# Carrying P1 into the bank of P6, P7 and P4 instead of into an SBUF tile

**Profiler page.** How to read it: one execution, slowest core, us unless ns; L and a number is a source line. 1 busy time by engine, 2 the same in 40 slices (tenths; PEclk the granted TensorE clock), 3 DMA queues, 4 the chain that set the end, 5 groups by cost and what they waited for, 6 DMA issues and landing times.

```text
span 786.3 us, 10140 instructions
## 1 busy us (share of the span) xinstructions
PE 776.8 (99%) x3934; PEld 642.1 (82%) x3934; DVE 434.4 (55%) x639; ACT 208.0 (26%) x292; POOL 430.7 (55%) x381
## 2 busy tenths in 40 slices
PE   9999999999999999999999999999998999999998
PEld 7888888888888888888888888888886788888887
DVE  6547874554554545445535445455479544636356
ACT  7432331221122212212222222122234222223110
POOL 8825485656557546565665475656667443342400
PEclk9999999999999999999999999999999999999999
DMA  9987211011110010310100111101000200100004
GB/s 328 329 291 235 79 57 54 0 54 55 41 53 28 28 54 1 93 55 0 54 28 27 54 41 55 53 1 53 29 26 3 78 23 5 54 27 1 0 1 161
DMA packets 26591, 51.31 MB, mean 65 GB/s; under 512 B 3112, under 2 KB 9008, under 8 KB 26544
## 3 DMA queue, kind: packets, MB, share of 16 engines
q1 hardware_dynamic: 26384, 50.64, 19.2%
q10 hardware_dynamic: 160, 0.02, 0.0%
HBM read 45.38 MB, written 5.28 MB: 64 GB/s over the span
## 4 chain that ended last, share of the span: by engine, by line
PE 94%; DVE 4%; issue 1%; POOL 1%; ACT 0%; ACTq 0%; DVEq 0%
PE banks L1303 41%; PE banks L1276 28%; PE banks L1286 15%; PE banks L1187 5%; PE banks L1199 1%; PE banks L1233 1%; PE banks L1223 1%; PE banks L1241 1%; DVE xs_l L804 0%; PE banks L1249 0%; DVE probs L862 0%; DVE qs L872 0%; PE banks L1164 0%; DVE acc L1005 0%; POOL w_l L516 0%
## 5 line engine op out<-in xcount | busy, mean ns | idle before, releaser
L1005 DVE TENSOR_TENSOR acc<-banks,acc 128x512 f32<-128x512 f32 x215 | 147.1, 690 | 148.3 <-PE banks L1303 135.5
L516 POOL TENSOR_TENSOR hl<-ring,hh 128x512 fp32r<-128x512 f32 x96 | 138.0, 1451 | 161.2 <-ACT hh L623 161.2
L623 ACT ACTIVATE hh<-ring 128x512 fp32r<-128x512 f32 x120 | 75.8, 632 | 404.1 <-DVE ring L981 345.3
L516 POOL TENSOR_TENSOR w_l<-up_raw,w_h 128x1024 fp32r<-128x1024 f32 x43 | 103.5, 2406 | 91.7 <-ACT w_h L623 91.7
L1303 PE MATMUL banks<-hh,d_h 128*128 128x512 f32 x384 | 149.4, 389 | 0.0
L1303 PE MATMUL banks<-hl,d_h 128*128 128x512 f32 x384 | 149.4, 389 | 0.0
L1303 PE MATMUL banks<-hh,d_l 128*128 128x512 f32 x384 | 149.4, 389 | 0.0
L1276 PE MATMUL banks<-xs_h,w_h 128*128 128x512 f32 x336 | 131.2, 391 | 3.9 <-DVE u L962 3.2
L1276 PE MATMUL banks<-xs_l,w_h 128*128 128x512 f32 x336 | 130.8, 389 | 0.0
L1276 PE MATMUL banks<-xs_h,w_l 128*128 128x512 f32 x336 | 130.8, 389 | 0.0
L1303 PEld LDWEIGHTS banks<-hh,d_l 128*128 128x128 f32 x384 | 72.1, 188 | 15.0
(11 more groups left out here) (133 smaller groups left out, 973.3 us busy)
## 6 DMA issues: line engine op xcount, KB each, us to landing
dn_raw<-in_moe_w SPq DMA_DIRECT2D x16, 512.0 KB, 3.3
up_raw<-in_moe_w SPq DMA_DIRECT2D x14, 512.0 KB, 3.3
w_raw<-in_w3T SPq DMA_DIRECT2D x16, 256.0 KB, 7.4
up_raw<-in_w SPq DMA_DIRECT2D x8, 512.0 KB, 3.3
pb<-route_scratch SPq DMA_DIRECT2D x12, 256.0 KB, 3.5
out<-acc SPq DMA_DIRECT2D x11, 256.0 KB, 2.1
wo_raw<-in_w_out SPq DMA_DIRECT2D x8, 256.0 KB, 6.9
chunk_w<-in_kT SPq DMA_DIRECT2D x8, 256.0 KB, 4.6
```

Source lines behind the costliest of these rows:

```text
L516: return tt(dst, whole, high.bitcast(F32), ALU.subtract)
L623: return nc.scalar.activation(dst, src, ACT.Copy)
L1005: tt(cols, group_bank(g), cols, ALU.add).then_inc(acc_done, 1)
```

**Timings so far.**

- time, median of 3 (lowest to highest): 787.13 us (786.87 to 787.39)
- profiled execution: its time, its span: 788.1 us, 786.3 us
- TensorE matmuls busy: 776.8 us (99%), 3934 matmuls
- VectorE busy: 434.4 us (55%), 639 instructions
- ScalarE busy: 208.0 us (26%), 292 instructions
- GpSimd busy: 430.7 us (55%), 381 instructions
- TensorE's waits for a u3 sum (L962): 3.2 us in 2 waits, the longest 1.6 us
- granted TensorE clock: 1.00 over the span
- the chain that ended last: TensorE, VectorE, issue, GpSimd: 94%, 4%, 1%, 1%

**Task.**

```python
# mixture of experts, E = 4, 512 -> 1024 -> 512
for e in range(E):
    h = np.maximum(x @ w1[e], 0.0)
    out += p[:, e:e + 1] * (h @ w2[e])
# projection
a = x @ w1
b = x @ w2
h = a * b @ w3
return (h @ w_out).astype(np.float32)
```

**Change tried.** ScalarE's `snapshot` writes P1 into bank_y instead of the SBUF tile `v1`. P6 then adds to what is in the bank (`start` is false) and waits for the copy. The copy waits for what P6 waited for before. u2, u3 and c21 are read from bank_y by a copy with no add; in the gated runs there is no c21 sum at all, and the gate reads bank_y. `c21_ready` is raised once that gate has finished. One matmul into bank_y, with `start` true, is added ahead of the first P1.

```diff
@@ -712,7 +712,9 @@
                 act.wait_ge(piece_done, made(w, "P1"))
                 if w > 0:
                     act.wait_ge(c21_ready, w)
-                copy(v1[:, :], bank_x).then_inc(v1_ready, 1)
+                else:
+                    act.wait_ge(probs_ready, 2 * NCH)
+                copy(bank_y, bank_x).then_inc(v1_ready, 1)
 
             def hidden_high(n):
                 Q, k = divmod(n, OUTS)
@@ -950,25 +952,24 @@
 
             def sum_u2(w):
                 dve.wait_ge(piece_done, made(w, "P6"))
-                dve.wait_ge(v1_ready, w + 1)
                 if w > 0:
                     dve.wait_ge(c12_ready, w)
-                tt(u2[:, :], v1[:, :], bank_y, ALU.add).then_inc(u2_ready, 1)
+                nc.vector.tensor_copy(u2[:, :], bank_y).then_inc(u2_ready, 1)
 
             def sum_u3(w):
                 dve.wait_ge(piece_done, made(w, "P7"))
                 if w > 0:
                     dve.wait_ge(c22_ready, w)
-                tt(u3[:, :], v1[:, :], bank_y, ALU.add).then_inc(u3_ready, 1)
+                nc.vector.tensor_copy(u3[:, :], bank_y).then_inc(u3_ready, 1)
 
             def sum_c22(w, dst):
                 dve.wait_ge(piece_done, made(w, "P5"))
                 dve.wait_ge(u3_ready, w + 1)
                 tt(dst, u3[:, :], bank_z, ALU.add).then_inc(c22_ready, 1)
 
-            def sum_c21(w, dst):
+            def copy_c21(w, dst):
                 dve.wait_ge(piece_done, made(w, "P4"))
-                tt(dst, v1[:, :], bank_y, ALU.add).then_inc(c21_ready, 1)
+                nc.vector.tensor_copy(dst, bank_y).then_inc(c21_ready, 1)
 
             def sum_c12(w, dst):
                 dve.wait_ge(piece_done, made(w, "P3"))
@@ -1025,10 +1026,11 @@
                     gate(n + 3, ring_at(n + 3))
 
                 def gate_c21():
+                    dve.wait_ge(piece_done, made(w, "P4"))
                     ring_free(n + 4)
-                    sum_c21(w, ring_at(n + 4))
-                    dve.wait_ge(c21_ready, w + 1)
-                    gate(n + 4, ring_at(n + 4))
+                    gate(n + 4, bank_y)
+                    dve.wait_ge(r_ready, n + 5)
+                    dve.sem_inc(c21_ready, 1)
 
                 def gate_c12():
                     ring_free(n + 5)
@@ -1109,7 +1111,7 @@
 
                     dve.wait_ge(h_lo, n)
                     sum_c22(w, a_tile[3])
-                    sum_c21(w, a_tile[1])
+                    copy_c21(w, a_tile[1])
                     sum_c12(w, a_tile[2])
                 else:
 
@@ -1133,10 +1135,11 @@
                     sum_c22(w, ring_at(n + 3))
                     dve.wait_ge(c22_ready, w + 1)
                     times(n + 3, ring_at(n + 3), a_tile[3])
+                    dve.wait_ge(piece_done, made(w, "P4"))
                     ring_free(n + 4)
-                    sum_c21(w, ring_at(n + 4))
-                    dve.wait_ge(c21_ready, w + 1)
-                    times(n + 4, ring_at(n + 4), a_tile[1])
+                    times(n + 4, bank_y, a_tile[1])
+                    dve.wait_ge(r_ready, n + 5)
+                    dve.sem_inc(c21_ready, 1)
                     hidden_low(n + 3)
                     ring_free(n + 5)
                     sum_c12(w, ring_at(n + 5))
@@ -1335,16 +1338,13 @@
 
             def p6(w):
 
-                if w > 0:
-                    pe.wait_ge(c21_ready, w)
-                else:
-                    pe.wait_ge(probs_ready, 2 * NCH)
+                pe.wait_ge(v1_ready, w + 1)
                 pe.wait_ge(ws_lo, w + 1)
                 if w in (0, NQ):
                     pe.wait_ge(t2_lo, 1 if w == 0 else 2)
                 if w == 0:
                     pe.wait_ge(tp_lo, 3)
-                product(bank_y, w % 2, S2, T2, True)
+                product(bank_y, w % 2, S2, T2, False)
 
             def ua(w):
                 u_free(w)
@@ -1400,6 +1400,10 @@
                 product(bank_z, w % 2, S4, B22, False)
 
 
+            pe.wait_ge(probs_ready, 2 * NCH)
+            pe.wait_ge(wa_lo, 1)
+            pe.wait_ge(b_lo, ST)
+            mm(bank_y, w_h[0][:, A11, 0:P], xs_h[:, B11, 0, :], start=True, stop=True)
             p1(0)
             ua(0)
             p2(0)
```

**Effect.** The edit hardly moved the run time (+0.46%).

The changed kernel takes 791.16 us (median of 5, 790.12 to 792.01) against 787.39 us (5 runs beside it, 786.87 to 788.02): ratio 1.0046, 95% interval 1.0031 to 1.006, so 3.8 us slower.

What follows compares the result with a forecast made beforehand. TensorE was taken to bound the kernel, its matmuls filling 776.8 of 786.3 us. 787.13 + 2.6 (wait in run 1) + 0.1 (run 17) + 0.23 (added matmul) = 790.1 us, range 789.0 to 791.6.

Steps and rivals of the forecast that it cites:

- The upper end: Top of the forecast range, 791.6 us: P6's wait for ScalarE's copy of P1 in run 1 costs the full 4.1 us.
- A VectorE pass saved is worth nothing by itself: Gated runs: one VectorE pass of about 0.69 us goes in each, worth nothing unless it ends a wait of TensorE.
- Only runs 1 and 17 have the wait open: Only there does P6 directly follow P1; in most runs two groups or Ua (2.72 us) hide the copy.
- The size of the wait in run 1: P6 waits for ScalarE's copy of P1: 4.1 us as it stood, 1.5 us sooner through VectorE, so 2.6 us.
- Run 17: P6 waits 0.85 us for the copy with hand-over; P4's 1.53 us wait for u3 swallows nearly all, 0.1 left.
- The added matmul: One matmul more on TensorE, ahead of the first P1, costs 0.23 us.

Runs made afterwards that it cites:

- run 0: No follow-up: one of the 16 expert runs inside each kernel; its c21 gate took 2.18 us before the change, 0.68 us after.
- run 16: No follow-up: one of the 24 runs inside each kernel; TensorE waits 1.6 us in it, before and after the change.

**Why the prediction was right, and where its sum was off.**

The changed kernel took 791.16 us against 787.39, 3.8 us more; 790.1 us had been forecast, 3.0 more, in a range of 789.0 to 791.6. Direction and mechanism were right. That the time fell into the range is in part luck: one term was missing, and the other was a little too large. The upper end, 791.6 us, was meant for the full wait of 4.1 us in run 1. With that wait put into the kernel before, and nothing else, 793.24 us were measured.

**The main cause.** P6 adds to the copy of P1 in the bank, so it waits until ScalarE has written it. In run 1 P6 stands right behind P1, and ScalarE, which works in order, makes the copy behind the last tile of run 0, for which it waits for VectorE's last gate (relu times a routing weight). TensorE stood still for 2.2 us there. In three of five executions the mean granted clock was then 0.998; in the one of them that was profiled TensorE ran at half the clock for about 3 us behind the wait, which cost 1.3 to 1.6 us more. With the twelve matmuls of Ua moved between P1 and P6 of run 1 alone, and the rest of the change kept, the kernel took 786.99 us, ratio 0.9999 (0.999 to 1.0008) to the kernel before. The same move in the kernel before took 787.09 us. So this one wait, and what follows from it, is the whole loss, to within the interval of 0.8 us.

**A VectorE pass saved is worth nothing by itself: right, but hardly tested.** VectorE has 20 instructions and 5.1 us less. From Ua of run 1 to P4 of run 16, through fifteen expert runs with one VectorE sum less each (that of c21, 0.69 us), TensorE's times in the two traces keep their distance of 3.68 us within 0.01. But in these fifteen runs VectorE was not done sooner either. The gate of c21 took 0.69 us out of SBUF before, as out of the bank now. The sum saved turned into idle time, since the c12 sum behind it waits for P3 (0.71 us in run 1). And the c12 gate, the last of the run, went from 1.05 to 1.80 us: at the end of run 1 it was done at 145.89 us against 141.46, 4.43 us later, where TensorE was 3.68 later. Why it got longer was not tested. Only in run 0, where the c21 gate took 2.18 us before, did the queue get shorter. The u steps cost 690 ns as copies out of the bank and 687 ns as adds.

**Only runs 1 and 17 have the wait open: right.** The profile names just two waits for the copy, of 2.2 and 0.67 us; where 2.72 us of other matmuls stand between P1 and P6 there is none.

**The size of the wait in run 1: 0.2 us too large.** 2.6 us had been estimated, 4.1 us less the 1.5 us by which VectorE would reach the last tile sooner. P6 began 2.37 us later than it could have, 2.21 of them idle. The estimate held back 0.7 us for the c12 gate, which still reads SBUF, and for P3, which must end first. But that gate took 1.24 us in run 0, little more than the 1.07 before, while the c21 gate took 0.68 us out of the bank, against 2.18 out of SBUF, and its sum of 0.68 us fell away. Counted from the start of run 0, the copy began 18.47 us in, against 20.20 (110.78 - 92.31 and 113.00 - 92.80), while the place where P6 could follow P1 hardly moved (109.05 - 92.31 = 16.74 against 109.51 - 92.80 = 16.71). With the new wait put into the kernel before, and nothing else changed, P6 waited 3.97 us, close to the 4.1 us of the sum, and the kernel took 793.24 us. So the lighter queue in run 0 was worth 1.8 us of the wait (3.97 - 2.21), not 1.5.

**The missing term: the clock.** The sum had no term for what TensorE does after a wait. In the changed kernel matmuls came every 0.427 us from about 112.7 to 115.7 us, in place of 0.227, which are the two levels of 1.2 and 2.4 GHz. From P6 to Ua of run 1 that made 11.29 us in place of 9.52. With eight matmuls of no use put into the wait TensorE stood still for 0.45 us only, P6 began at the same moment, the stretch took 9.66 us and the kernel 789.55 us, with a clock of 1.000 in all five executions. With the wait at 3.97 us the clock was below 1.000 in all five, and with the wait at 2.2 us in three of five, where the two others took 790.1 and 790.3 us. Waits of 1.6 us (in run 16, before and after) and of 1.5 us (in run 17, before) brought no such stretch of slow matmuls: the granted clock stayed at 1.00 there. The Trainium skill, "TensorE: Matmul & The Clock Gate", section "What's actually happening", describes a monitor that passes half or all of the clock's pulses by how busy TensorE has been of late. The traces agree, with these two spacings, and with the filled wait, behind which the full rate stayed.

With the measured terms the loss is 2.37 (the wait, with the hand-over) + 1.77 (the slow stretch) + 0.23 (the added matmul) - 0.20 (run 0) - 0.32 (run 17) = 3.85 us; 3.8 us were measured. The forecast had 2.6 + 0.1 + 0.23.

**Run 17: right, and a little better.** 0.85 us of wait was expected, with the hand-over, nearly all of it taken up by a later wait for u3. P6 waited 0.67 us (0.83 with the hand-over), and P4 waited 0.25 us in place of 1.53. TensorE even won 0.32 us, since the chain on ScalarE and GpSimd behind the copy got shorter: GpSimd's fourth sum of weights (line 568) took 0.74 us there, against 1.06 before. It overlapped VectorE's `hl` rounding by 0.46 us before and by 0.27 after, which is a likely reason, but was not tested.

**The added matmul: right in size.** 0.23 us expected and found (0.34 us from its start to the next, but the first matmul of P1, which took 0.34 as the first in the row, now takes 0.23), and 0.20 us of it were made good in run 0, most of it in two short gaps that the kernel before has there. The Trainium skill, "PSUM — Partial Sum Buffer", section "The four PSUM rules", says that a matmul without the start flag adds to what another engine wrote only where an earlier matmul has marked the place, which would be what this matmul is for. No run here left it out.

**What to carry to other kernels.**

When a copy moves from beside TensorE's path onto it (the accumulator is seeded, in place of added to later), list every place where the consumer follows its producer with no other matmuls between, above all the odd orders at the start of a loop: one such place in 24 cost all of 3.8 us here, and a move of twelve matmuls took it back. Price such a wait of TensorE with the slow matmuls that may follow it (here 1.3 to 1.6 us on top of 2.2). And saved passes on an engine that is half idle pay only where a wait of TensorE hangs on them. Before counting on one, look at what the passes behind it do: in fifteen of sixteen expert runs the saved 0.69 us became idle time, and the gate behind took 0.75 us longer, so that VectorE finished later than before.

**What the runs showed of the hardware.**

A wait of 2.2 us lowered the clock in three of five executions of one and the same kernel, and its times fall apart with it, 790.1 to 790.3 and 791.2 to 792.0 us. Five executions are too few to give the odds. Eight matmuls that compute nothing of use, put into that wait, made the kernel 1.3 to 1.6 us faster. In one trace each, the price did not grow with the wait: the stretch behind it was longer by 1.77 us after 2.21 us of idleness and by 1.64 us after 3.97.

A gate, one VectorE pass over 128x512 float32, took 0.69 us wherever its first input was in a bank. With both large inputs in SBUF it took from 0.69 to 2.18 us, by its place in the run: the mean was 861 ns over 48 such gates before and 1255 ns over the 32 left after, so 16 fewer of them saved only 1.1 us. Having GpSimd at work beside it does not decide it alone: the c21 gates of 0.69 us ran beside its `hl` roundings too. GpSimd's `hl` roundings got shorter with it, from a mean of 1451 to 1296 ns, though nothing of theirs was changed; it bought no time, as TensorE waited for none of them.

ScalarE's copy of 128x512 took 582 ns on average into a bank and 597 ns into SBUF, so the place of the copy cost nothing; only the wait for it did.
